# One stretch for the probability-value products of a tile, in an attention and two-block kernel on one Trainium2 core

### What is the reference?

```python
scores = scale * q @ k.T + bias        # 2 batches, 8 heads, 768 tokens, head size 64
a = softmax(where(keep, scores, -1e9)) # keep: 8 global keys and the last 96 + own tile
x = a @ v                              # 1536 tokens x 512
h = x @ w_in                           # 1536 x 1024
solu = h * softmax(h)
ln = (solu - mean) / sqrt(var + 1e-6) * g_ln
x1 = ln @ w_out                        # 1536 x 512
h2 = x1 @ w_in2                        # 1536 x 2048
out = silu(h2) @ w_out2                # 1536 x 512
```

### Which lines change?

From tile 3 on, TensorE no longer interleaves the four groups of products of a tile with other work. All four pairs are transposed and copied first, and `all_values(i)` then runs the sixteen products in one go, between the two parts of the second half of `project`. `turn_probs(i, 3)` moves ahead, `project(i - 2, 0)` is split in two parts with `turn_probs(i, 2)` between them, and the two early `scores` go around `turn_probs(i, 3)`. Four buffers `probs_t` hold the pairs; the two new ones lie in the third and fourth piece of the `w_raw` ring, which is free by then. A copy now waits for the products of the tile before that read its buffer. ACT's order follows: `copy_probs_t(i, 2)` stands ahead of `square`, `copy_probs_t(i, 3)` right behind it and ahead of the `exps`, and `x_high` ahead of `copy_x1`. Tiles 0 to 2 keep their order and the two buffers. No work is added or taken away.

```diff
--- before.py
+++ after.py
@@ -115,6 +115,9 @@
     late_k_raw = sb("late_k_raw", [P, UH * KEYS], F32)
     late_q_raw = sb("late_q_raw", [P, UH * P], F32)
     assert here[0] <= w_raw_start + 2 * W_PIECE * 4
+    here[0] = w_raw_start + 2 * W_PIECE * 4
+    probs_t += [sb(f"probs_t{b}", [HALF_KEYS, 4 * P], F32) for b in range(2, PAIRS)]
+    assert here[0] <= w_raw_end
     here[0] = w_raw_end
     x_hi = sb("x_hi", [P, BANK], F32R)
     x_lo = sb("x_lo", [P, BANK], F32R)
@@ -358,6 +361,18 @@
 
         return 0 <= t < TILES
 
+    def probs_t_of(t, p):
+
+        return probs_t[p % 2 if early(t) else p]
+
+    def probs_t_free(t, p):
+
+        if early(t):
+            return PAIRS * t + p - 1
+        if t == 3:
+            return PAIRS * t - 1 + p if p < 2 else 0
+        return PAIRS * (t - 1) + p + 1
+
     def chunk_steps(eng, g, make, use):
 
 
@@ -800,13 +815,18 @@
                 else:
                     products(t, s, b, p)
 
+            def all_values(t):
+
+                for p in range(PAIRS):
+                    values(t, p)
+
             def products(t, s, b, p):
                 for e in range(2):
                     h = 2 * b + e
                     for c in range(2):
                         last = nc.tensor.matmul(x_t_ps[e * DH:(e + 1) * DH, p * P:(p + 1) * P],
                                                 values_of(t, s)[:, c, h * DH:(h + 1) * DH],
-                                                probs_t[b][:, (2 * e + c) * P:(2 * e + c + 1) * P],
+                                                probs_t_of(t, p)[:, (2 * e + c) * P:(2 * e + c + 1) * P],
                                                 start=(c == 0), stop=(c == 1))
                 last.then_inc(pv_done, 1)
 
@@ -884,19 +904,17 @@
                 turn_probs(i, 0)
                 turn_u(i - 2, 1)
                 hidden(i - 1, 1)
-                values(i, 0)
                 turn_probs(i, 1)
                 turn_x1(i - 3)
-                project(i - 2, 0)
-                values(i, 1)
+                project(i - 2, 0, 0)
                 turn_probs(i, 2)
+                project(i - 2, 0, 1)
                 scores(i + 1, 0)
+                turn_probs(i, 3)
                 scores(i + 1, 1)
                 project(i - 2, 1, 0)
-                values(i, 2)
-                turn_probs(i, 3)
+                all_values(i)
                 project(i - 2, 1, 1)
-                values(i, 3)
                 scores(i + 1, 2)
                 scores(i + 1, 3)
 
@@ -969,19 +987,17 @@
                 scores(3, 2)
                 scores(3, 3)
                 hidden(2, 1)
-                values(3, 0)
                 turn_probs(3, 1)
                 turn_x1(0)
-                project(1, 0)
-                values(3, 1)
+                project(1, 0, 0)
                 turn_probs(3, 2)
+                project(1, 0, 1)
                 scores(4, 0)
+                turn_probs(3, 3)
                 scores(4, 1)
                 project(1, 1, 0)
-                values(3, 2)
-                turn_probs(3, 3)
+                all_values(3)
                 project(1, 1, 1)
-                values(3, 3)
                 scores(4, 2)
                 scores(4, 3)
 
@@ -1137,10 +1153,9 @@
                 last.then_inc(exp_done, 1)
 
             def copy_probs_t(t, p):
-                b = p % 2
                 act.wait_ge(probs_turned, PAIRS * t + p + 1)
-                after(act, pv_done, PAIRS * t + p - 1)
-                nc.scalar.activation(probs_t[b][:, :], probs_t_ps[0:HALF_KEYS, :], ACT.Copy).then_inc(probs_t_done, 1)
+                after(act, pv_done, probs_t_free(t, p))
+                nc.scalar.activation(probs_t_of(t, p)[:, :], probs_t_ps[0:HALF_KEYS, :], ACT.Copy).then_inc(probs_t_done, 1)
 
             def u_high(t, r):
                 if t == 0:
@@ -1160,13 +1175,13 @@
                 hidden_exp(i - 1)
                 if there(i - 3):
                     x1_high(i - 3)
+                copy_probs_t(i, 2)
                 square(i - 1)
-                copy_probs_t(i, 2)
+                copy_probs_t(i, 3)
                 exps(i + 1, 0)
                 exps(i + 1, 1)
-                copy_probs_t(i, 3)
+                x_high(i)
                 copy_x1(i - 2)
-                x_high(i)
 
             def x_high(t):
                 act.wait_ge(pv_done, PAIRS * (t + 1))
@@ -1245,13 +1260,13 @@
                 exps(3, 3)
                 hidden_exp(2)
                 x1_high(0)
+                copy_probs_t(3, 2)
                 square(2)
-                copy_probs_t(3, 2)
+                copy_probs_t(3, 3)
                 exps(4, 0)
                 exps(4, 1)
-                copy_probs_t(3, 3)
+                x_high(3)
                 copy_x1(1)
-                x_high(3)
 
             def copy_x1(t):
                 act.wait_ge(project_done, 2 * t + 2)
@@ -1425,10 +1440,9 @@
                 nc.vector.reciprocal(exp_inv[:, p, :], exp_den[:, p, :]).then_inc(inv_done, 1)
 
             def copy_probs_t(t, p):
-                b = p % 2
                 dve.wait_ge(probs_turned, PAIRS * t + p + 1)
-                after(dve, pv_done, PAIRS * t + p - 1)
-                nc.vector.tensor_copy(probs_t[b][:, :], probs_t_ps[0:HALF_KEYS, :]).then_inc(probs_t_done, 1)
+                after(dve, pv_done, probs_t_free(t, p))
+                nc.vector.tensor_copy(probs_t_of(t, p)[:, :], probs_t_ps[0:HALF_KEYS, :]).then_inc(probs_t_done, 1)
 
             def u_low(t, r):
                 dve.wait_ge(u_hi_done, 2 * t + r + 1)
```

### What did one profiled run look like?

How to read it: one execution, slowest core, us unless ns; L and a number is a source line. 1 busy time by engine, 2 the same in 40 slices (tenths; PEclk the granted TensorE clock), 3 DMA queues, 4 the chain that set the end, 5 groups by cost and what they waited for, 6 DMA issues and landing times.

```text
span 542.5 us, 8447 instructions
## 1 busy us (share of the span) xinstructions
PE 516.7 (95%) x2864; PEld 438.3 (81%) x2864; DVE 228.2 (42%) x568; ACT 212.3 (39%) x509; POOL 296.6 (55%) x407
## 2 busy tenths in 40 slices
PE   7676879999999999999999999999999999999997
PEld 5455658877877787876889899899889998998996
DVE  7386775575666556563531121331221211213222
ACT  6475555655565565554531121121222211211212
POOL 7632565687669768741516455354464554553640
PEclk9788879999999999999999999999999999999999
DMA  8842250532442242202111121221221212212233
GB/s 218 241 153 83 60 139 1 144 93 79 120 140 77 74 145 84 80 19 79 39 40 51 66 77 39 77 77 39 77 56 62 77 45 72 77 39 77 72 121 116
DMA packets 21567, 46.50 MB, mean 86 GB/s; under 512 B 3040, under 2 KB 8608, under 8 KB 21536
## 3 DMA queue, kind: packets, MB, share of 16 engines
q1 hardware_dynamic: 21296, 45.50, 28.1%
q10 hardware_dynamic: 240, 0.61, 0.5%
HBM read 42.95 MB, written 3.15 MB: 85 GB/s over the span
## 4 chain that ended last, share of the span: by engine, by line
PE 89%; DVE 5%; POOL 3%; issue 2%; ACT 1%; POOLq 0%; ACTq 0%
PE hidden_ps L1033 25%; PE x_ps L865 12%; PE hidden_ps L820 10%; PE score_ps L1076 8%; PE x_t_ps L807 5%; PE probs_t_ps L779 5%; PE probs_t_ps L1076 4%; PE x_ps L1076 4%; PE x_t_ps L1076 4%; PE turn_ps L1076 4%; PE score_ps L769 2%; PE turn_ps L848 2%; PE score_ps L770 2%; PE hidden_ps L835 2%; DVE w_out_lo L1391 1%
## 5 line engine op out<-in xcount | busy, mean ns | idle before, releaser
L1571 DVE TENSOR_TENSOR act_lo<-act_f,act_hi 128x384 fp32r<-128x384 f32 x64 | 54.6, 854 | 196.4 <-ACT act_hi L1272 196.4
L1270 ACT ACTIVATE act_f<-hidden_ps 128x384 f32<-128x384 f32 x64 | 31.5, 492 | 193.5 <-PE hidden_ps L1033 193.5
L741 POOL TENSOR_TENSOR w_lo<-w_raw,w_hi 128x512 fp32r<-128x512 f32 x64 | 87.5, 1367 | 5.3
L1033 PE MATMUL hidden_ps<-x_hi,w_lo 128*128 128x384 f32 x256 | 85.9, 336 | 0.0
L1033 PE MATMUL hidden_ps<-x_hi,w_hi 128*128 128x384 f32 x256 | 85.9, 336 | 0.0
L1033 PE MATMUL hidden_ps<-x_lo,w_hi 128*128 128x384 f32 x256 | 85.7, 335 | 0.0
L738 POOL TENSOR_TENSOR wait_mark<-stat 128x1 f32<-128x1 f32 x60 | 12.0, 200 | 124.8 <-PE x_ps L1076 122.9
L626 POOL TENSOR_SCALAR probs<-probs,exp_inv 128x232 f32<-128x232 f32 x84 | 41.0, 506 | 60.1 <-DVE exp_inv L1418 60.1
L1135 ACT ACTIVATE probs<-logits,low_logit 128x232 f32<-128x232 f32 x96 | 45.7, 478 | 12.3 <-DVE low_logit L1405 12.3
L1033 PEld LDWEIGHTS hidden_ps<-x_hi,w_hi 128*128 128x128 f32 x256 | 48.1, 188 | 1.2
L1033 PEld LDWEIGHTS hidden_ps<-x_lo,w_hi 128*128 128x128 f32 x256 | 48.1, 188 | 1.2
(11 more groups left out here) (162 smaller groups left out, 1129.5 us busy)
## 6 DMA issues: line engine op xcount, KB each, us to landing
w_raw<-w SPq DMA_DIRECT2D x32, 512.0 KB, 3.6
v_sb<-v_win SPq DMA_DIRECT2D x22, 224.0 KB
k_raw<-k_t SPq DMA_DIRECT2D x20, 232.0 KB, 3.7
late_k_raw<-k_t SPq DMA_DIRECT2D x18, 232.0 KB, 3.6
out<-out_sb SPq DMA_DIRECT2D x12, 256.0 KB, 3.1
q_raw<-q_t SPq DMA_DIRECT2D x21, 128.0 KB, 3.5
late_q_raw<-q_t SPq DMA_DIRECT2D x18, 128.0 KB, 3.5
w_raw<-w_in SPq DMA_DIRECT2D x4, 512.0 KB, 8.4
```

Of the source, the lines that this page charges most:

```text
L741: nc.gpsimd.tensor_tensor(w2_lo[b][:, cols], w2_raw[b][:, cols], w2_hi[b][:, cols].bitcast(F32), ALU.subtract).then_inc(w2_split_done, 1)
L1033: last = nc.tensor.matmul(hid2_ps[s], w[b][:, k * P:(k + 1) * P], x[:, k, start:start + HALF], start=(k == 0 and m == 0), stop=(k == KD - ...
L1571: nc.vector.tensor_tensor(act_lo[b][:, s * HALF:(s + 1) * HALF], act_f[s][:, :], act_hi[b][:, s * HALF:(s + 1) * HALF].bitcast(F32), ALU.s ...
```

### How long did it take before?

| | |
|---|---|
| Time, median of 3 runs | 545.01 us (543.06 to 545.06) |
| The profiled execution's own time | 544.3 us |
| Its span, first to last instruction | 542.5 us |
| Granted TensorE clock, mean of the span | 0.978 |
| TensorE busy | 516.7 us, 95% |
| One step, i = 4 to 10 | 19.10 us |

### Faster or slower?

New time over old: 0.982, so faster.

| | before | changed |
|---|---|---|
| Median, us | 545.03 (543.06 to 545.15, 4 runs) | 534.37 (534.11 to 535.16, 4 runs) |
| Ratio to before, 95% interval | | 0.982 (0.9803 to 0.9836) |
| Span of the profiled execution, us | 542.5 | 532.7 |
| One step, i = 4 to 10, us | 19.10 | 18.04 |

The change makes the kernel 1.8% faster by the ratio above and by the spans, which are 9.8 us apart; the medians of four runs are 10.7 us apart. The forecast was 535.3 us, in a range of 532.0 to 540.5.

A forecast was written before the change was run, and what follows sets the result against it. TensorE, busy 95% of the span, was taken as the bound. Gains of 6.9, 1.0, 0.5 and 1.05, together 9.4 us, took 544.3 to 534.9; with the runs' median 0.7 higher, 535.3 was predicted, range 532 to 540.5.

The forecast's parts named there:

- TensorE's own work is the bound of the steps: Steps on TensorE, busy throughout 19.10 us: only less time for its own work helps; a step should become 18.1 us.
- Edges of 0.29 a group: TensorE empties entering and leaving each of four product groups, 0.29 us; one stretch drops three, 0.88 us a step.
- The Trainium skill's rule on weight loads: Loads overlap a running matmul only on other row groups; products share rows, so a longer stretch would save nothing.
- The branch: Branch around pair 3, now inside the product stretch: taken to cost 0, at most 0.35 us a step.
- The wait for x_low: First hidden of a step waits 0.17 us for x_low; 0 to 0.17 goes, 0.1 taken.
- The new waits: TensorE's turn_probs and scores come due earlier, against other engines' results: no cost expected, two margins 0.2 and 0.3 us.
- the first rival: Waits at turn_probs(i, 2) and scores(i+1, 0) replace the edges: 540 us, or 537.7 with half of it; chance 0.20.
- Step three: Step of tile 3: saves 0.98 us, but TensorE waits about 0.5 for GpSimd's probabilities of pair 2; gain 0.5.
- Behind the last tile: hidden(11, 0) waited 1.05 us for x_low; six matmuls of project now stand between and cover it; gain 1.05.
- the third rival: Narrow work put together makes TensorE's clock fall, 3 us in each of nine steps: 562 us; chance 0.05.
- The sum: Steps 4 to 10 6.9, step 11 1.0, step three 0.5, end 1.05: together 9.4 us gained.
- The second block: It runs on TensorE as well, so the steps' gain should reach the end of the program whole.

The follow-up runs named there:

- scores_earlier: Changed kernel with the next tile's first scores ahead of the second part of project in steps 4 to 11: 544.17 us, ratio 0.999, a step of 19.34.
- two_stretches: Changed kernel with the sixteen products in two stretches of eight from tile 3 on: 538.47 us, ratio to before 0.9882, a step of 18.47.
- copy_x1_first: Changed kernel with copy_x1 ahead of x_high on ScalarE again: 542.9 us, ratio 0.9966, a step of 18.90.
- wide_products_before: Kernel before with each product at 128 value columns instead of 64 from tile 3 on: 550.49 us, ratio 1.012, a step of 19.83.
- changed_again: The changed kernel unaltered, run once more beside the one with step three mended, on the same chip: 534.85 us.

### Why was the prediction right, point by point?

- *TensorE's own work is the bound of the steps*: right. The step is 18.04 us for the 18.1 forecast, and TensorE has no listed wait in steps 4 to 11.
- *Edges of 0.29 a group, three of them gone*: right in kind, shown by the counts of stretches and by the full-width products. 0.83 us a step against 0.88: the products inside run at 0.11 as taken, but the one exit left is of the dearer kind, 0.20.
- *The Trainium skill's rule on weight loads* ("TensorE: Matmul & The Clock Gate", Part 3, The mechanism), by which nothing would be saved: fallen. The merge saved 0.83 us a step. All loads use the same rows, and 32 of them take 1.78 of the 1.95 us that 32 loads and 32 matmuls add together; one after the other, this would leave 0.17 us for all the matmuls.
- *The branch*: nothing, as taken.
- *The wait for x_low*: sized at 0.1 and measured at 0.19 (2.93 to 2.74). The step that failed by a little is VectorE's chain behind norm_u: x_low ended at 18.2, not 18.35, because it starts as the reciprocals in front of it end and took 0.66, not 0.69. With 0.83 this makes 1.02 of the 1.06; 0.04 stays unplaced. The forecast of the step is as close as it is since two misses offset each other: the edges were taken 0.05 too high and this wait 0.09 too low.
- *The new waits*: none came. The copy of pair 1 was as early as read (8.85 for 9.0). The margin to GpSimd's q_lo was about 0.1 and not 0.3, as scores_earlier shows; the first rival was nearer than its numbers said.
- *Step three*: 0.30 for 0.5. I gave it 0.1 for x_low, but its hidden had no such wait before: project(0, 1) stands between the products of tile 2 and it, and its first two turn_u are 3.20 us apart in both kernels. Its stretch saves 0.83; the wait for GpSimd's probabilities is 0.52 as read (due 91.85, started 92.37).
- *Behind the last tile*: 1.21 for 1.05. hidden(11, 0) started at 254.04, 1.50 behind turn_u, and starts 0.36 behind it now: 1.14. I had counted to the end of x_low and from a start at 0.41. The other 0.07 lies in the rows behind.
- *The clock*: 1.00 in all of the steps of the changed kernel's first trace, from 82 to 250 us; the third rival had no part.
- *The sum*: 9.8 us by the spans for 9.4. That the medians are 10.7 apart may lie in the first 82 us, whose spread I did not forecast; the runs without a trace can't show it.
- *The second block* passes the gain on whole: from turn_u(11, 0) to the end 272.2 us in both.

### What carries over to other kernels?

On an engine that never waits there can still be time to win: compare what a group of small matmuls adds to the chain with what its loads fill, and with what its followers cost elsewhere. If the group uses another width of the array than its neighbours, in and out together cost 0.3 to 0.4 us here, and it pays to put all such work of a tile in one stretch, at the price of more buffers. Then order the engines that read its result so that no short copy waits ahead of them for later work: with the old order behind the new stretch, 0.86 us a step would have been lost again, as much as the merge brings.

### What did the runs show that was not expected?

- A float32 product of this kind (two loads and two matmuls) is priced by the width of its weights: 64 columns 0.11 us, 128 columns 0.22, for the same 128 moving columns. Half the width is half the time, apart from the edges; four half-width products with their edges (0.73) still beat four at full width (0.89).
- The exit costs more into scores or wide matmuls (0.20) than into transposes (0.14). Why was not tried.
- The same work of the first 82 us took from 78.7 to 82.9 us. In the window from 66 to 82 us, where the kernel before and two_stretches have stretches of half clock, copy_x1_first has none and starts step three 3.2 us earlier than the kernel before. The granted clock is the third number from the right; the kernel before is in the first block and copy_x1_first in the second:

```profile
74.00:82.00 8.00, 7.12 (x26) 5.52 (x27) 4.65 (x18) 3.93 (x9) 3.72 (x8) 0.57 0.42 122
```

```profile
74.00:82.00 8.00, 6.50 (x33) 5.21 (x33) 5.18 (x14) 3.78 (x9) 5.51 (x9) 1.00 0.43 122
```

Ahead of it TensorE waits in every kernel (2.87 us at 71.4 in the kernel before). That wait for a copy of probabilities is 1.0 us in the two traces in which the clock stays full from 66 to 82 us, copy_x1_first and wide_products_before, and 1.0 to 2.9 in the others; which of the two brings the other was not tried. The two traces of the changed kernel differ by 1.8 us in span, and all of it lies ahead of step 4: in changed_again step three starts 2.2 us earlier and takes 0.5 longer.
